# Linear attention woven between the matmuls of two feed-forward layers: one attention slot on TensorE in every second step instead of one in each step

**Trace summary.** The page is one execution under the profiler, slowest core; times in us unless marked ns, Lnnn a source line. Parts: engine busy times, 40 slices in busy tenths (PEclk is TensorE's granted clock), DMA queues, the critical chain, the costliest instruction groups (busy, mean ns, idle before and its releaser), DMA issues.

```text
span 1014.4 us, 24676 instructions
## 1 busy us (share of the span) xinstructions
PE 963.1 (95%) x9344; PEld 774.4 (76%) x9344; DVE 563.9 (56%) x1055; ACT 511.6 (50%) x1430; POOL 214.0 (21%) x158
## 2 busy tenths in 40 slices
PE   5475899999999999999999999999999999999998
PEld 3243688778878877887788888888888888888887
DVE  6982877776688777668643334343343343433433
ACT  4377456765666576567655455443232332423322
POOL 3660652333415232441000012420000000000000
PEclk9698799999999999999999999999999999999999
DMA  9653323342334334233201312311010010010000
GB/s 297 167 133 92 115 66 88 78 122 59 100 105 104 91 77 122 48 98 105 44 14 36 109 31 79 94 63 63 1 45 17 0 62 0 0 62 0 32 1 31
DMA packets 66629, 72.28 MB, mean 71 GB/s; under 512 B 32608, under 2 KB 47328, under 8 KB 65120
## 3 DMA queue, kind: packets, MB, share of 16 engines
q1 hardware_dynamic: 52240, 57.83, 20.2%
q10 hardware_dynamic: 14288, 13.07, 4.5%
HBM read 55.93 MB, written 14.94 MB: 70 GB/s over the span
## 4 chain that ended last, share of the span: by engine, by line
PE 91%; DVE 3%; ACT 3%; DMA 1%; issue 1%; SPq 0%; ACTq 0%
PE acc_ps L928 14%; PE h_ps L910 13%; PE h_ps L912 13%; PE acc_ps L930 13%; PE h_ps L911 13%; PE acc_ps L932 13%; PE a_ps L840 3%; PE a_ps L879 2%; PE a_ps L884 2%; PE a_ps L850 2%; PE a_ps L864 1%; PE a_ps L830 1%; DVE rk L508 1%; ACT a_sb L659 1%; ACT a_sb L653 1%
## 5 line engine op out<-in xcount | busy, mean ns | idle before, releaser
L571 DVE TENSOR_TENSOR g_lo<-h_ps,g_hi 128x512 fp32r<-128x512 f32 x192 | 132.3, 689 | 185.0 <-ACT g_hi L741 185.0
L928 PE MATMUL acc_ps<-g_hi,wout_hi 128*128 128x512 f32 x576 | 233.5, 405 | 0.0
L910 PE MATMUL h_ps<-x_hi,win_hi 128*128 128x512 f32 x576 | 226.4, 393 | 4.1 <-DVE x_lo L551 4.1
L741 ACT CAST g_hi<-h_ps 128x512 fp32r<-128x512 f32 x192 | 112.7, 587 | 228.6 <-PE acc_ps L932 209.9
L912 PE MATMUL h_ps<-x_hi,win_lo 128*128 128x512 f32 x576 | 225.4, 391 | 0.0
L911 PE MATMUL h_ps<-x_lo,win_hi 128*128 128x512 f32 x576 | 225.3, 391 | 0.0
L930 PE MATMUL acc_ps<-g_lo,wout_hi 128*128 128x512 f32 x576 | 225.2, 391 | 0.0
L932 PE MATMUL acc_ps<-g_hi,wout_lo 128*128 128x512 f32 x576 | 224.7, 390 | 0.0
L910 PEld LDWEIGHTS h_ps<-x_hi,win_hi 128*128 128x128 f32 x576 | 108.8, 189 | 29.5 <-issue 6.7
L928 PEld LDWEIGHTS acc_ps<-g_hi,wout_hi 128*128 128x128 f32 x576 | 108.0, 187 | 28.5 <-issue 6.7
L564 DVE TENSOR_TENSOR h_ps<-h_ps,g 128x512 f32<-128x512 f32 x96 | 67.1, 699 | 109.3 <-ACT g L732 109.3
(11 more groups left out here) (89 smaller groups left out, 961.2 us busy)
## 6 DMA issues: line engine op xcount, KB each, us to landing
nat<-nat_dram SPq DMA_DIRECT2D x10, 1152.0 KB, 7.4
rk<-dt_dram SPq DMA_DIRECT2D x48, 192.0 KB, 4.1
a_sb<-coef_dram SPq DMA_DIRECT2D x384, 2.0 KB
stage<-wt_dram SPq DMA_DIRECT2D x16, 384.0 KB, 3.3
wb<-dt_dram SPq DMA_DIRECT2D x48, 96.0 KB, 3.6
v_sb<-v_dram SPq DMA_DIRECT2D x24, 192.0 KB, 3.1
x_dram<-yt ACTq DMA_DIRECT2D x96, 48.0 KB, 1.8
z_dram<-ys SPq DMA_DIRECT2D x6, 768.0 KB, 5.6
```

What stands on the lines that cost most here:

```text
L571: nc.vector.tensor_tensor(g_lo[:, f % 2], h_ps[f % 2][:], g_hi[:, f % 2].bitcast(F32), ALU.subtract).then_inc(S["g_lo_ready"], 1)
L741: nc.scalar.copy(g_hi[:, f % 2], h_ps[f % 2][:]).then_inc(S["g_hi_ready"], 1)
L910: nc.tensor.matmul(h_ps[f % 2][:], win_hi[:, p, c, cols], x_hi[:, c], start=(c == 0), stop=False)
L928: nc.tensor.matmul(acc_ps[m][:], wout_hi[:, f // 2, f % 2, cols], g_hi[:, f % 2], start=(f == 0), stop=False)
```

**Starting point.**

- median of 3 runs: 1021.73 us (1021.28 to 1024.36)
- the profiled execution: own time, span: 1016.51 us, 1014.4 us
- busy share of the span: PE, DVE, ACT, POOL: 95%, 56%, 50%, 21%
- share of the chain of waits: PE, DVE, ACT, DMA: 91%, 3%, 3%, 1%
- mean granted TensorE clock: 0.98

**Task.**

```python
for t in range(S):                       # B=4, H=8, S=768, D=48
    cur = einsum('bhd,bhe->bhde', u[None] * k[t], v[t])
    y[t] = einsum('bhd,bhde->bhe', r[t], state + cur)
    state = w[t][..., None] * state + einsum('bhd,bhe->bhde', k[t], v[t])
x = y.transpose(0, 2, 1, 3).reshape(B * S, H * D)      # 3072 x 384
h = x @ w_in;  x = where(h > 0, h, exp(min(h, 0)) - 1) @ w_out     # first layer
h = x @ w_in2; out = (h * sigmoid(h)) @ w_out2                     # second layer
```

**Change tried.** In the first layer a group's two slots become one, in every second step: TensorE first multiplies the next group's levels and then does this group's key-value products and values. VectorE takes the doublings of the steps without a slot ahead of the gate, and those of the others after the state update; ScalarE puts its high part of the gated rows (`high_g`) ahead of the attention work, and copies the outputs of one group and the coefficients of the next in one go. The small matmuls of `multiply` are issued in another order (`crossed`), the state holds only the diagonal block of each head, and the key-value products move to the bank of the totals.

In the prologue two sets of PSUM banks alternate for the level products, the low parts of the last eight weight pieces go from TensorE and ScalarE to GpSimd, the stores of y and the loads of x and of some weights go to the SyncE queue, the first decay load waits only for a small memset, and the doublings of the second tile's second batch (`BATCH + 1`) stand ahead of the first feed-forward step on VectorE.

```diff
-        state = sb("state", [128, BATCH * PAIRS, 2 * HD])
+        state = sb("state", [128, BATCH * PAIRS, HD])
...
-        acc_ps = [bank(f"acc_ps{m}") for m in range(KC)]
+        acc2_ps = ctx.enter_context(nc.psum_tensor("acc2_ps", [128, 2, 512], F32))
+        acc_ps = [acc2_ps[:, 0], acc2_ps[:, 1], bank("acc_ps2")]
...
-        turned_ps, kv_ps = a_ps[:, 0, 2 * C:2 * C + 2 * ROWS], a_ps[0:ROWS, 1, 2 * C:2 * C + 4 * HD]
-        y_ps = a_ps[:, 0, 2 * C:4 * C]
+        y_ps = a_ps[:, 1, 2 * C:4 * C]
         totals_ps = bank("totals_ps")
+        kv_ps = totals_ps[0:ROWS, 512 - 2 * HD:512]
...
+        def coef_banks(gr):
+            if isinstance(gr, int) and gr < 2 * BATCH and gr % 2 == 1:
+                return acc2_ps
+            return a_ps
...
+            def store_x(b, j):
+                sp.wait_ge(S["yt_ready"], 2 * b + j + 1)
+                dst = x_d.rearrange("(p a e) (i b t) -> i b a e p t", a=2, e=HD, b=BATCH, t=C)
+                for a in range(2):
+                    sp.dma_start(dst[0, b, a, :, 2 * j:2 * j + 2],
+                                 yt[HOFF * a:HOFF * a + HD, j]).then_inc(S[f"x_stored{j}"], 16)
...
             for b in range(BATCH):
                 for s in range(4):
                     slot(0, b, s)
+                    for k in POOL_WEIGHTS.get((b, s), ()):
+                        low_weight(0, k)
...
+                    slots = carried_slots(layer, i, f)
+                    for t, b, s in slots:
+                        if s % 2 == 0:
+                            double(i + t, b, s)
                     if f < FC - 2:
                         gate(layer, n, f + 2)
                     elif not end:
                         gate(1 if last else layer, n + 1, f + 2 - FC)
-                    for t, b, s in carried_slots(layer, i, f):
-                        update(i + t, b, s)
-                        double(i + t, b, s)
+                    for t, b, s in slots:
+                        if s % 2 == 1:
+                            update(i + t, b, s)
+                            double(i + t, b, s)
                         sums(i + t, b, s)
...
                     double(0, b, s)
                     if 4 * b + s < 4 * BATCH - 1:
                         sums(0, b, s)
+            for lv in range(5):
+                scale(BATCH + 1, 1, 2, lv)
             low_first_x(slice(0, TOK - C), 0, 2)
             low_first_x(slice(TOK - C, TOK), 2, 1)
-            double(1, 0, 0)
+            for lv in range(5, DOUBLE):
+                scale(BATCH + 1, 1, 2, lv)
             gate(0, 0, 0)
             update(1, 0, 1)
             sums(0, BATCH - 1, 3)
             low_g(0, 0)
-            double(1, 0, 1)
             gate(0, 0, 1)
-            double(1, 0, 2)
             low_g(0, 1)
             update(1, 0, 3)
+            double(1, 0, 3)
             for s in range(4):
...
             def slot(i, b, s):
-                gr = 2 * (BATCH * i + b) + s // 2
-                if s % 2 == 0:
-                    slot0(gr, b % 2, s // 2)
-                else:
-                    slot1(gr, BATCH * i + b, i, b, s // 2)
+                bt, j = BATCH * i + b, s // 2
+                if s % 2 == 1:
+                    outputs(2 * bt + j, bt, i, b, j)
+                    if exists(2 * bt + j + 1, 2 * BATCH * TILES):
+                        coefficients(2 * bt + j + 1, (b + j) % 2, 1 - j)
...
+                        high_g(*follow[1:])
                     for t, b, s in carried_slots(layer, i, f):
                         slot(i + t, b, s)
-                    if f < FC - 2 or not end:
-                        high_g(*follow[1:])
...
-            slot(0, 0, 0)
+            coefficients(0, 0, 0)
             for gr in range(2 * BATCH):
+                high_weight(0, EARLY + gr)
+                if gr < 2 * BATCH - 1:
+                    coefficients(gr + 1, (gr + 1) // 2 % 2, (gr + 1) % 2)
                 first_state(gr)
-                if gr == 2 * BATCH - 1:
-                    load_first_x(slice(0, TOK - C), BATCH - 1, "x_early")
-                slot(0, gr // 2, 2 * (gr % 2) + 1)
-                slot((gr + 1) // 8, (gr + 1) // 2 % BATCH, 2 * ((gr + 1) % 2))
-                low_weight(EARLY + gr)
-                if EARLY + 1 + gr < 2 * PIECES:
-                    high_weight(0, EARLY + 1 + gr)
+                outputs(gr, gr // 2, 0, gr // 2, gr % 2)
+            coefficients(2 * BATCH, 0, 0)
             high_first_x(slice(0, TOK - C), 2, "x_early")
-            load_first_x(slice(TOK - C, TOK), BATCH, "x_loaded")
-            act.wait_ge(S["prod_ready"], 3 * SUMS)
-            act.dma_start(nat[:], nat_d[3]).then_inc(S["nat_loaded"], 16)
             high_first_x(slice(TOK - C, TOK), 1, "x_loaded")
             expo(0, 0, 0)
...
+                banks = coef_banks(gr)
+                if isinstance(gr, int) and gr < 2 * BATCH:
+                    need(pe, S["a_ready"], gr - 1)
+                    if gr % 2 == 1:
+                        pe.wait_ge(S["w_lo_ready"], 2 * EARLY)
+                else:
+                    pe.wait_ge(S["a_ready"], gr)
+                if not isinstance(gr, int) or gr > 2 * BATCH + 1:
+                    pe.wait_ge(S["yt_ready"], gr - 1)
+                    pe.wait_ge(S["s_updated"], gr - 1 + BATCH * PAIRS // 2)
                 for q in range(2):
...
                     k = min(h, 32)
+                    blocks = [(x, lo) for x in range(m) for lo in range(0, h, k)]
...
+                        for (x, lo), a in crossed(blocks):
+                            rows = slice(HOFF * a, HOFF * a + HD)
+                            at = 2 * h * x + lo
+                            ins = nc.tensor.matmul(
+                                banks[at:at + k, a, C * q + 2 * h * x + h:C * q + 2 * h * x + 2 * h],
+                                e_rk[rows, par, e, 1, p, h * x + lo:h * x + lo + k],
+                                e_rk[rows, par, e, 0, p, h * x:h * x + h], start=True, stop=True)
...
+                heads = [(2 * j + q, C * q, a) for q in range(2) for a in range(2)]
+                for p, lo, a in heads:
+                    rows = slice(HOFF * a, HOFF * a + HD)
+                    ins = nc.tensor.matmul(y[rows, lo:lo + C], v_sb[:, par, p, HD * a:HD * a + HD],
+                                           a_sb[:, par, 2 * p + a], start=first or lo == 0, stop=first)
+                for p, lo, a in () if first else heads:
+                    rows = slice(HOFF * a, HOFF * a + HD)
+                    ins = nc.tensor.matmul(y[rows, lo:lo + C], state[rows, PAIRS * b + p],
+                                           rk[rows, b, 0, p], start=False, stop=lo > 0)
                 ins.then_inc(S["y_done"], 1)
...
             def slot(i, b, s):
                 bt, j = BATCH * i + b, s // 2
-                if s % 2 == 0:
-                    multiply(bt, 2 * bt + j, b, j)
-                else:
-                    keys_values(2 * i + b // 2, 2 * bt + j, b % 2, j, kv_ps)
+                if s % 2 == 1:
+                    if exists(2 * bt + j + 1, 2 * BATCH * TILES):
+                        multiply(bt + j, 2 * bt + j + 1, (b + j) % BATCH, 1 - j)
+                    keys_values(2 * i + b // 2, 2 * bt + j, b % 2, j)
                     values(2 * i + b // 2, 2 * bt + j, b, j)
...
-            slot(0, 0, 0)
+            multiply(0, 0, 0, 0)
+            multiply(0, 1, 0, 1)
             for gr in range(2 * BATCH):
                 b, j = gr // 2, gr % 2
-                keys_values(b // 2, gr, b % 2, j, kv_early[j], 2)
+                keys_values(b // 2, gr, b % 2, j, early=True)
                 values(b // 2, gr, b, j)
-                slot((gr + 1) // 8, (gr + 1) // 2 % BATCH, 2 * ((gr + 1) % 2))
-                split_weight(EARLY + gr)
+                if gr < 2 * BATCH - 1:
+                    multiply((gr + 2) // 2, gr + 2, (gr + 2) // 2 % BATCH, gr % 2)
             up(0, 0, 0, True)
             slot(1, 0, 1)
             up(0, 0, 1, True)
-            slot(1, 0, 2)
             slot(1, 0, 3)
             layers(pe, ffn, written_out=True)
...
+def crossed(blocks):
+    pairs = list(zip(blocks[0::2], blocks[1::2]))
+    straight = [step for x, y in pairs for step in ((x, 0), (y, 1))]
+    return straight + [step for x, y in pairs for step in ((y, 0), (x, 1))]
...
-DOUBLINGS = (((1, 0), (1, 1), (1, 2)), ((1, 3), (1, 4)), ((1, 5), (1, 6)), ())
+DOUBLINGS = (((1, 2), (1, 3)), ((1, 4),), ((1, 5), (1, 6)), ((2, 0), (2, 1)))
...
+POOL_WEIGHTS = {(1, 0): (8,), (1, 1): (9,), (1, 2): (10,), (2, 0): (11,), (2, 1): (12,), (2, 2): (13,),
+                (3, 0): (14,), (3, 1): (15,)}
```

More of the change, by code:

```diff
@@ L124, in build @@
         prods = (prod[:, 0:WIDE], prod[:, WIDE:WIDE + DIAG])
-        kv_early = [h_ps[j][0:ROWS, 0:4 * HD] for j in range(2)]
+        kv_early = [h_ps[j][0:ROWS, 0:2 * HD] for j in range(2)]
+        y_early = [h_ps[j][:, 2 * HD:2 * HD + 2 * C] for j in range(2)]
+        def coef_banks(gr):
```

(142 more changed lines are left out.)

3 lines of the change are left out of this document (2 added, 1 removed).

**Effect.** Slower: a run takes 2.1% more time than it did.

The changed kernel takes 1041.06 us (median, 1040.09 to 1043.90) against 1023.03 us of the kernel before beside it: a ratio of 1.021, interval 1.0177 to 1.0244. It is slower, by about 18 us, and outside the range. The profiled execution has a span of 1038.1 us against 1014.4 us, 23.7 us more.

A forecast was written before the change was run, and what follows sets the result against it. It took the prologue as bound by a chain through ScalarE, then TensorE as the bound (99.95 of 100 us busy). Savings of 12 us (prologue) and 9 us (slot switches) made 21 us: 1001 us, range 988 to 1015 us.

The forecast's parts named there:

- The sum: Whole kernel: 12 us from eight prologue groups plus 9 us from first-layer slot switches, 21 us saved.
- The prediction's case for a loss: First layer: TensorE waits 0.9 us for the low gated part in 38 groups, costing 34 us, ending at 1035 us; slower 0.07.
- The prologue: Before the first layer's steps: each of eight groups falls from 6.70 to about 5.2 us, giving 12 us.
- The slots: First layer: some 38 groups each save one switch of 0.24 us, or 9 us.
- The price of a switch: First layer, TensorE: leaving a slot costs 0.19 us and entering one perhaps 0.05 us, 0.24 us per switch.
- The crossed order of the small matmuls: First-layer small matmuls: their number stays, and the new order was given nothing.
- the forecast 21 us: Whole kernel: total expected saving, 12 us in the prologue and 9 us in the first layer.

**Why the prediction was wrong.**

**The main cause.** The forecast was 1001 us and the kernel took 1041 us, because ScalarE, which works its queue in order, reaches the copy of a tile's feed-forward sums too late. In the last step of a tile it now waits with the high gated part for that step's down matmuls, then copies the attention outputs and issues their store, then copies the coefficients of the next group (3.0 us), and then the sums; TensorE idles up to 4.1 us at each of four tile ends (15.8 us in all), and the step behind each wait, run in part at the lower clock (0.57 granted over the 4 us behind the second), takes 1.5 to 2.3 us more than a steady one. The same order delays the store of the last attention outputs, so that TensorE waits 2.4 us for the last tile's x (0.3 us with the order put back; 1.0 us in an execution that kept the order and in which the store landed 1.4 us sooner). With both orders put back at the tile ends alone, the kernel took 1018.07 us, 0.999 of the kernel before (0.9966 to 1.0013), where the change stood at 1.021. Either half alone is not enough: with only the sums moved ahead of the coefficients it was 1.0058, with only the high part put back behind the attention work 1.0119.

**The step that failed.** The sum added up what was saved in steady steps and took it that TensorE, 99.95% busy, would stay so. It asked of VectorE and ScalarE only their busy share. ScalarE was busy 59% of the time in the steady stretch after, and still late, for once in a tile its queue has one more piece of work with a deadline, and the merged slot put the longest piece, which before fell into another step, ahead of it. The prediction's case for a loss named the wrong engine and the wrong place: VectorE's doublings holding up the low gated part in each of 38 groups. No wait on that part shows in the changed kernel, so that its 1035 us come near the measured 1041 us is luck. In the steady steps TensorE waits for next to nothing; the loss sits in the tile ends.

**The prologue.** Expected was 5.2 us a group in place of 6.7 us, 12 us in all, although VectorE alone, by the prediction's own reading, needed 5.6 us a group. From the second group's key-value products to the eighth's a group took 6.34 us (6.68 us before), with VectorE, which had taken on more doublings, busy 39.55 of 40 us. The first down matmul did come 10.0 us earlier, near the 12 us by luck: 7.5 us of it come from the second group, which follows the first after 5.1 instead of 13.0 us. Little of it lasted. TensorE waited 4.0 us for VectorE's decays and ran slowly after, so that the second step's first down matmul came only 4.0 us earlier; by tile 0's last two steps 3.8 us were left, and the delay at the tile's end took them. Over all kernels with the new prologue the first down matmul came anywhere from 107.6 to 114.3 us, and the second step's always from 121.1 to 124.1 us (127.5 us before): the first step was early, but the second's inputs set the pace. Those hung on SyncE's queue: VectorE waited for GpSimd's products, whose input was loaded at 103 us, behind 32 loads of coefficients in the queue that the change had filled. With that load issued at 87 us from ScalarE's queue the wait was gone, but the kernel took 1037.65 us, a ratio of 1.021, the same as without this, since the load collided with that of x and a stall of 2.4 us in TensorE's state matmuls took the rest. What releases that stall is not shown. In all six kernels with the new prologue it lasted 0.6 to 2.4 us and ended 1.25 to 1.40 us after a transfer in the profile's instruction queue had ended, which suggests that TensorE waited for its own instructions; no run tried it.

**The slots.** Expected were 0.24 us for each switch saved, 9 us. A steady pair of steps fell from 11.09 to 11.02 us only, some 3 us in 38 groups. The price of a switch was about right (its 0.05 us for entering a slot came from no row), but the change paid most of it back: four state matmuls took 0.57 us where with 112 rows they took 0.44 us, and with 112 rows the pair took 10.88 us, 0.21 us below the kernel before. The narrower state reads the rows of one head, so that the value matmuls over all rows and the state matmuls over 48 rows stand side by side in a slot. The Trainium skill says in "TensorEngine Tiling (Array Packing)", section "Key Properties", that changing the tiling mode, and not merely the tile, drains TensorE; the 0.13 us agree with that, though no run parts the drain from other costs of the narrower rows. The crossed order of the small matmuls was given nothing, and gave nothing: they take 0.72 and 0.32 us in a steady slot, before and after.

**What is left of the change.** With the tile ends mended, tiles 1 to 3 take 89.7 to 89.9 us, against 89.0 to 89.4 us before: the steady steps gain 0.6 us a tile, and the steps around the tile's end (13, 14 and 0) cost about 1.6 us more than steady ones, against 0.3 to 0.6 us before; in these, TensorE waits 0.4 us for the coefficients and 0.4 us for VectorE's third of the sums. The first down matmul comes 11.5 us earlier than before, but tile 0 takes 10.9 us more: 7.8 us in its first two steps, and 3.0 us in the two around the stall. So nothing is left of the forecast 21 us, though the tile ends are mended: the prologue's gain was lost in tile 0, and the slots' gain was small.

**What to carry to other kernels.**

When work of two slots is merged, do not only add up what the bounding engine saves: lay out the queue of each other engine in the one step per tile that carries extra work, and put what the bounding engine waits for ahead of what can wait. A busy share of 59% says nothing of a deadline in an in-order queue. A gain in a prologue counts only where the first steady step's inputs come earlier as well, so follow the chain through the first tile before entering it in the sum.

**What the runs showed of the hardware.**

An idle stretch of 4.06 us on TensorE was followed by matmuls of 512 columns mostly 0.43 us apart instead of 0.23 us, at a granted clock of 0.57, and the step took some 1.7 us more, so that the wait cost two fifths as much again. All four such waits of the changed kernel (3.6 to 4.1 us) were followed by matmuls 0.43 us apart, but the length of a wait does not settle it. In the run with the late load on ScalarE's queue a wait of 3.60 us was followed by matmuls 0.23 us apart at a granted clock of 1.00 and a step of 6.90 us, near the steady 6.78 us. With ScalarE's order within a step put back, waits of 1.3 to 1.5 us were followed by steps of 7.0 us, and one of 1.79 us by matmuls 0.43 us apart and a step of 8.6 us. Where the sums went out ahead of the coefficients, three waits of 0.98 us were followed by steps of 6.9 us.

In the prologue, where TensorE's busy time from 40 to 80 us fell from 25.29 to 20.59 us, the granted clock of that stretch fell from 0.81 to 0.59. SyncE's queue issued 16 small loads in 5.5 us, 0.35 us each, and a load behind 32 of them waited for all.
